# Forming the mixture's prepared weights on GpSimd instead of VectorE, in a pipeline of its own from the third pair on

### Which function is being tuned?

```python
# attention out -> x, 2304 tokens x 512
h = x @ w_in;  r = np.maximum(h, 0.0);  x = (s * (r * r) + b) @ w_out
logits = x @ w_gate;  logits = logits - logits.max();  P = np.exp(logits)
for _ in range(8):
    P /= P.sum(1, keepdims=True) + 1e-09
    P /= P.sum(0, keepdims=True) + 1e-09
    P *= N / E
for e in range(8):
    h = np.maximum(x @ w1[e], 0.0)          # w1[e]: 512 x 1024
    out += P[:, e:e + 1] * (h @ w2[e])      # w2[e]: 1024 x 512
```

### What was edited?

`pair_mix` and `pair_up_lo` (from pair 2 on), and all of `turn_mix` and `turn_lo`, move from VectorE's program to GpSimd's, where a loop over the periods runs them. ScalarE still forms the high parts: `turn_hi` of a pair moves from the beginning of the next period to the end of its own, and that of a late turn from the end of the period to its middle. In the DMA queue `put_turn` of a pair comes behind the load of the next raw w2, and that load now waits for `pair_dn_ready` too. Pairs 0 and 1 and `pair_dn_lo` stay on VectorE.

```diff
@@ SyncE
                     sp.wait_ge(turn_made, n - 2)
+                    sp.wait_ge(pair_dn_ready, max(DN_ORDER[2:n]) + 1)
...
-                if pair > 2:
-                    put_turn(TURN_ORDER.index(pair - 1))
                 if pair in LATE_TURNS:
                     load_pair_dn(2 + TURN_ORDER.index(pair))
...
-                put_pair_dn(pair)
                 if pair in LATE_TURNS:
                     put_turn(TURN_ORDER.index(LATE_TURNS[pair]))
+                put_pair_dn(pair)
                 if pair + 1 < ALL_PAIRS:
                     load_pair_dn(2 + TURN_ORDER.index(pair) + 1)
+                    put_turn(TURN_ORDER.index(pair))
@@ GpSimd (bodies of the four as before, with nc.gpsimd for nc.vector)
+            for g in range(FIRST):
+                pair = pair_up_due(g)
+                if pair:
+                    pair_mix(pair)
+                if g in LATE_TURNS:
+                    turn_mix(TURN_ORDER.index(LATE_TURNS[g]))
+                if pair:
+                    pair_up_lo(pair, 0)
+                    pair_up_lo(pair, 1)
+                if g in LATE_TURNS:
+                    turn_lo(TURN_ORDER.index(LATE_TURNS[g]))
+                if g >= 2:
+                    turn_mix(TURN_ORDER.index(g))
+                    turn_lo(TURN_ORDER.index(g))
@@ ScalarE, period(g)
-                if g > 2:
-                    turn_hi(TURN_ORDER.index(g - 1))
                 if up_due:
                     pair_up_hi(up_due, 0)
...
                 if up_due:
                     pair_up_hi(up_due, 1)
+                if g in LATE_TURNS:
+                    turn_hi(TURN_ORDER.index(LATE_TURNS[g]))
...
-                if g in LATE_TURNS:
-                    turn_hi(TURN_ORDER.index(LATE_TURNS[g]))
-                if g == FIRST - 1:
-                    turn_hi(ALL_PAIRS - 1)
+                if g >= 2:
+                    turn_hi(TURN_ORDER.index(g))
@@ VectorE, period(g)
-                if up_due:
-                    pair_mix(up_due)
...
-                if up_due:
-                    pair_up_lo(up_due, 0)
...
-                if g > 2:
-                    turn_lo(TURN_ORDER.index(g - 1))
-                if g in LATE_TURNS:
-                    turn_mix(TURN_ORDER.index(LATE_TURNS[g]))
...
-                if up_due and g > 0:
-                    pair_up_lo(up_due, 1)
...
-                if g in LATE_TURNS:
-                    turn_lo(TURN_ORDER.index(LATE_TURNS[g]))
-                if g >= 2:
-                    turn_mix(TURN_ORDER.index(g))
...
-                if g == FIRST - 1:
-                    turn_lo(ALL_PAIRS - 1)
@@ VectorE, streamed, n == 0
                         dve.wait_ge(turn_ready, ALL_PAIRS)
+                        dve.wait_ge(pair_dn_ready, ALL_PAIRS)
```

More of the change, by code:

```diff
@@ L560, in _, with pair_up_due @@
             sp.wait_ge(stored, 16 * BLOCKS)
+        def pair_up_due(g):
+            return {0: 2, 1: None, 2: 3}.get(g, g + 1 if g + 1 < ALL_PAIRS else None)
         @block.gpsimd
@@ L569, in _, with pair_mix @@
                                     base=0, pattern=[[-1, P]], channel_multiplier=1).then_inc(const_made, 1)
+            def pair_mix(k):
+                mx = mixed_first if k < PAIRS else mixed
+                w = raw_up[:, :, :].rearrange("p s (h n) -> p (s h) n", h=2)
+                pool.wait_ge(pair_up_loaded, 16 * (k + 1))
+                if k == PAIRS:
+                    pool.wait_ge(fold_ready, STEPS * ETILES)
+                if k > 0:
+                    pool.wait_ge(pair_ready, 2 * k)
+                t1, t2, t3, t4 = [mx[:, m - T3, :] for m in (T1, T2, T3, T4)]
+                nc.gpsimd.tensor_tensor(t1, w[:, 0], w[:, 2], ALU.subtract).then_inc(t1_made, 1)
+                nc.gpsimd.tensor_tensor(t3, w[:, 1], w[:, 0], ALU.subtract)
+                pool.wait_ge(t1_made, k + 1)
+                nc.gpsimd.tensor_tensor(t2, w[:, 1], t1, ALU.subtract).then_inc(t2_made, 1)
+                pool.wait_ge(t2_made, k + 1)
+                nc.gpsimd.tensor_tensor(t4, w[:, 3], t2, ALU.subtract).then_inc(t_made, 1)
@@ new lines, in pair_up_lo @@
+            def pair_up_lo(k, part):
+                pool.wait_ge(pair_hi_made, 2 * k + part + 1)
+                if part == 0:
+                    src = raw_up[:, :, :].rearrange("p s (h n) -> p (s h) n", h=2)[:, 1:]
+                else:
+                    src = (mixed_first if k < PAIRS else mixed)[:, :, :]
+                k_ = slice(0, 3) if part == 0 else slice(3, 7)
+                hi, lo = [w_pair[k % RINGS][:, k_, x, :] for x in range(2)]
+                nc.gpsimd.tensor_tensor(lo, src, hi.bitcast(F32), ALU.subtract).then_inc(pair_ready, 1)
@@ new lines, in turn_mix @@
+            def turn_mix(m):
+                w = raw_dn[:, :, :].rearrange("p s (h n) -> p s h n", h=2)
+                pool.wait_ge(pair_dn_loaded, 16 * (m + 3))
+                if m == 0:
+                    pool.wait_ge(fold_ready, STEPS * ETILES)
+                else:
+                    pool.wait_ge(turn_ready, m)
+                nc.gpsimd.tensor_tensor(turned_sums[:, 0, :], w[:, 1, 1], w[:, 1, 0], ALU.subtract).then_inc(turn_1_made, 1)
+                nc.gpsimd.tensor_tensor(turned_sums[:, 2, :], w[:, 1, 1], w[:, 0, 1], ALU.subtract)
+                pool.wait_ge(turn_1_made, m + 1)
+                nc.gpsimd.tensor_tensor(turned_sums[:, 1, :], w[:, 0, 1], turned_sums[:, 0, :],
+                                        ALU.subtract).then_inc(turn_2_made, 1)
+                pool.wait_ge(turn_2_made, m + 1)
+                nc.gpsimd.tensor_tensor(turned_sums[:, 3, :], w[:, 0, 0], turned_sums[:, 1, :],
+                                        ALU.subtract).then_inc(turn_made, 1)
@@ new lines, in turn_lo @@
+            def turn_lo(m):
+                pool.wait_ge(turn_hi_made, m + 1)
+                nc.gpsimd.tensor_tensor(turned_parts[:, :, 1, :], turned_sums[:, :, :],
+                                        turned_parts[:, :, 0, :].bitcast(F32), ALU.subtract).then_inc(turn_ready, 1)
+            for g in range(FIRST):
[12 more added lines that the diff above has]
+                    turn_lo(TURN_ORDER.index(g))
@@ L575, in dense_tiles @@
                     tile(u, t, None, 0)
-        def pair_up_due(g):
-            return {0: 2, 1: None, 2: 3}.get(g, g + 1 if g + 1 < ALL_PAIRS else None)
         def fold_steps_dense(u, t, j):
@@ L1471, in pair_dn_lo @@
                                         ALU.subtract).then_inc(pair_dn_ready, 1)
[L1473 to L1493, removed]
             def fold_sources(kk):
@@ L1660, in period @@
                 e, p = divmod(g, PAIRS)
-                up_due = pair_up_due(g)
                 def take(n):
@@ L1715, in period @@
                     take_gate(TILES - 1)
-                if g == 0:
-                    pair_up_lo(up_due, 1)
                 dve.wait_ge(block_hi_made, 4 * g + 2)
```

### Where does the old version spend its time?

One profiled execution on the slowest core, in us unless ns is written; L12 is line 12 of the kernel. 1 busy time (PEld: TensorE's weight loads), 2 busy tenths in 40 slices (PEclk: granted clock), 3 DMA queues, 4 the chain that ended last, 5 costly groups with the idle time before them and its releaser, 6 DMA issues.

```text
span 1971.1 us, 34177 instructions
## 1 busy us (share of the span) xinstructions
PE 1934.1 (98%) x12829; PEld 1855.1 (94%) x12829; DVE 1401.3 (71%) x2733; ACT 801.6 (41%) x1520; POOL 0.8 (0%) x7
## 2 busy tenths in 40 slices
PE   6999999999999999999999999999999999999999
PEld 6999999999788888888889999999999999999999
DVE  5555454456688877877767777777777777777777
ACT  4433343344444444444434344344344344344342
POOL 0000000000000000000000000000000000000000
PEclk8999999999999999999999999999999999999999
DMA  5212120046777777878798777777789777777775
GB/s 182 64 50 66 38 86 1 33 160 238 281 293 292 288 304 305 308 303 312 302 379 281 254 245 250 251 246 251 252 301 333 254 242 252 254 243 250 254 242 181
DMA packets 134291, 449.46 MB, mean 228 GB/s; under 512 B 12528, under 2 KB 12528, under 8 KB 125936
## 3 DMA queue, kind: packets, MB, share of 16 engines
q1 hardware_dynamic: 134128, 447.28, 63.5%
HBM read 308.56 MB, written 138.67 MB: 227 GB/s over the span
## 4 chain that ended last, share of the span: by engine, by line
PE 89%; DVE 5%; DMA 3%; issue 1%; ACT 1%; SPq 0%; DVEq 0%; ACTq 0%
PE ps L827 33%; PE ps L985 24%; PE ps L863 12%; PE ps L718 10%; PE ps L736 9%; DMA w_block<-blocks_out 2%; PE ps L678 1%; PE ps L657 1%; DMA raw_dn<-in_w 1%; PE ps L664 0%; DVE w_dn_pairs L1470 0%; PE ps L756 0%; DVE relu L1602 0%; DVE hid_lo L1655 0%; DMA raw_up<-in_w 0%
## 5 line engine op out<-in xcount | busy, mean ns | idle before, releaser
L985 PE MATMUL ps<-w_stages,h 128*128 128x256 f32 x4032 | 549.3, 281 | 1.1 <-DVE x_or_acc L1830 1.1
L985 PEld LDWEIGHTS ps<-w_stages,h 128*128 128x128 f32 x4032 | 532.5, 189 | 1.2 <-DVE h L1761 1.2
L1830 DVE SCALAR_TENSOR_TENSOR x_or_acc<-ps,gate,x_or_acc 128x256 f32<-128x256 f32 x648 | 299.4, 480 | 30.9 <-PE ps L985 30.9
L827 PE MATMUL ps<-xe,w_block 128*128 128x384 f32 x1536 | 308.6, 336 | 0.7 <-DMA w_block<-blocks_out 0.7
L827 PEld LDWEIGHTS ps<-xe,w_block 128*128 128x128 f32 x1536 | 257.7, 188 | 1.5 <-issue 0.8
L863 PE MATMUL ps<-w_dn_pairs,hid_hi 128*128 128x512 f32 x768 | 241.5, 395 | 7.3 <-DVE hid_lo L1655 5.0
L827 PE MATMUL ps<-xf,w_block 128*128 128x384 f32 x1152 | 232.2, 336 | 4.8 <-DMA w_block<-blocks_out 4.7
L827 PEld LDWEIGHTS ps<-xf,w_block 128*128 128x128 f32 x1152 | 193.0, 188 | 6.7 <-issue 6.6
L1761 DVE TENSOR_TENSOR h<-s,h 128x384 fp32r<-128x384 f32 x256 | 141.5, 553 | 74.0 <-ACT h L1262 74.0
L863 PEld LDWEIGHTS ps<-w_dn_pairs,hid_hi 128*128 128x128 f32 x768 | 141.3, 189 | 26.9 <-DVE w_dn_pairs L1470 5.6
L863 PE MATMUL ps<-w_dn_pairs,hid_lo 128*128 128x512 f32 x384 | 153.3, 399 | 0.0
(11 more groups left out here) (153 smaller groups left out, 2510.2 us busy)
## 6 DMA issues: line engine op xcount, KB each, us to landing
w_stages<-stages_out SPq DMA_DIRECT2D x96, 1024.0 KB, 6.8
w_block<-blocks_out SPq DMA_DIRECT2D x128, 512.0 KB, 3.7
blocks_out<-w_pair SPq DMA_DIRECT2D x32, 1792.0 KB, 7.4
w_block<-blocks_out SPq DMA_DIRECT2D x192, 256.0 KB, 5.8
stages_out<-turned_parts SPq DMA_DIRECT2D x32, 1024.0 KB, 5.0
stages_out<-w_dn_pairs SPq DMA_DIRECT2D x32, 768.0 KB, 5.4
raw_dn<-in_w SPq DMA_DIRECT2D x34, 512.0 KB, 3.7
raw_up<-in_w SPq DMA_DIRECT2D x32, 512.0 KB, 3.7
```

What stands on the lines that cost most here:

```text
L827: last = nc.tensor.matmul(bank, weights[:, c * P:(c + 1) * P], x_of(idx)[:, x, c * TILE:(c + 1) * TILE], start=(begins and c == 0 and m == ...
L985: last = nc.tensor.matmul(ps[:, at, 0:HALF], h[(2 * n + r) % RINGS][:, j, x, tokens], w_stage(j)[:, r, w, :], start=(j in (S1, A11, A12) a ...
L1830: nc.vector.scalar_tensor_tensor(out=dst, in0=ps[:, at, 0:HALF], scalar=scale, in1=dst, op0=ALU.mult, op1=ALU.add).then_inc(stage_taken, 1)
```

### How long did it take before?

| What | Value |
|---|---|
| Time, median of three | 1970.84 us |
| Profiled execution: its own time / its span | 1972.84 us / 1971.1 us |
| TensorE busy | 1934.1 us, 98% |
| VectorE busy | 1401.3 us, 71% |
| ScalarE busy | 801.6 us, 41% |
| GpSimd busy | 0.8 us, 7 instructions |
| Granted TensorE clock, mean | 0.995 |
| 560 to 700 us: TensorE / VectorE / ScalarE busy | 139.59 / 118.97 / 60.44 of 140.00 us |
| 700 to 850 us: TensorE / VectorE / ScalarE busy | 144.96 / 116.69 / 65.71 of 150.00 us |
| 850 to 970 us: TensorE / VectorE / ScalarE busy | 119.03 / 95.57 / 54.45 of 120.00 us |

### What happened to the run time?

Slower: a run takes 0.72% more time than it did.

| | before | after |
|---|---|---|
| Time, median (six runs each, same chip) | 1971.94 us (1965.18 to 1975.8) | 1984.9 us (1981.92 to 1988.22) |
| Ratio, 95% interval | | 1.0072, 1.0050 to 1.0093 |
| Span of the profiled execution | 1971.1 us | 1983.3 us |
| First copy (`p1`) of period 3 to that of period 31 | 450.49 us | 462.16 us |
| From the copy of period 31 to the end | 980.27 us | 980.76 us |

The account below looks back on a forecast made before the run. The prediction took TensorE to bound the stage of the 32 periods, with about 5.0 us to gain from relieving VectorE. It took 7 us of added cost on the 1971.94 us of before and predicted 1978 us, range 1964 to 2010.

Parts of the forecast that it names:

- relieving VectorE can give back about 5.0 us and little more: Stage of 32 periods: TensorE waits only 5.0 us for VectorE's low parts, so moving work off VectorE gains about that, 0.25%.
- the pipeline fits in most periods, barely: Period of 15.64 us: VectorE's 6.7 us of moved work fits if GpSimd needs up to 2.3 times as long; estimate 13 us.
- GpSimd holds VectorE up: c22's low part has 0.21 us slack; one small GpSimd subtraction costs up to 0.2 to 0.7 us in some periods, 0 to 20 us.
- the two late turns keep their waits of 5.0 us or add a few: Two periods with double w2 work behind one raw buffer: TensorE's waits stay at 5.0 us or grow by a few.
- 7 us taken for late turns and blocking together: Added cost taken in the forecast, after late turns' waits and GpSimd and VectorE blocking each other: 7 us.
- The way to the other side: VectorE, relieved, ends its low parts earlier, both TensorE waits of 5.0 us vanish and GpSimd keeps up: 1965 us.

### Why the prediction came out as it did

The prediction said 1978 us, in a range of 1964 to 2010, slower being likeliest. The kernel took 1984.9 us, 0.72% (0.50 to 0.93%) more than the 1971.94 us of before.

**The main cause.** In the two late periods, 17 and 21, which turn two w2 pairs instead of one (four sums and a low part for each), GpSimd's chain of two turns is too long: TensorE stands longer for the low part of c22, one of the four hidden blocks of a period, 10.9 us in all instead of 5.0. Of the 11.7 us by which the stage of the 32 periods grew in the trace, 7.3 us lie in these two periods, each taken with its follower. The chain acts in two ways. It delays the next raw w2: in period 17 its load left 10.37 us after the period's first copy instead of 6.35, and ScalarE's copy of what it brought came 2.65 us later. And it holds VectorE up, whose low parts of w2 and c22 then took 0.74 us longer together. With the late turns' subtractions put back on VectorE, and the load of raw w2 ahead of that of w1, these periods were back to 0.9 us over before, and the kernel took 1976.93 us. With the load ahead alone they gave back 3.1 us of the 7.3 (1980.27 us): raw w2 then arrived earlier than before the change, but VectorE's low part of it took 3.22 us instead of 1.22 beside GpSimd. Asking for raw w2 earlier still, by an order that let w1's sums wait, gained nothing more (1982.18 us): ScalarE, in order, then stood 3.87 us for those sums.

**The second cause.** The other 24 periods grew by 4.3 us together, periods 24 to 28 for instance from 15.64 to between 15.90 and 15.97 us, because GpSimd's four sums of w2 run beside VectorE's low parts of w2 and c22. With the sums cut to one element, these periods came back to 15.64 us, and the kernel took 1971.57 us; with the cut, the earlier load and the late turns on VectorE together, the kernel took 1969.8 us, no different from before (ratio 1.0004, interval 0.9992 to 1.0015).

**Step by step.**

- That relieving VectorE can give back about 5.0 us and little more was not contradicted. VectorE's busy time fell by 136 us and nothing of it reached the end, not even with both costs taken away (ratio 1.0004); TensorE was busy for the same 98% of the span.
- That the pipeline fits in most periods, barely, if GpSimd needs up to 2.3 times as long, was right. A pair's GpSimd instructions took 14.1 us against VectorE's 6.7, 2.1 times, and GpSimd still waited about 1.8 us for ScalarE in each turn. The subtraction of 768 elements, early in the period, took 1.85 us against 0.95, 1.94 times. The Trainium skill, "GPSIMD Engine Reference", section 3.1, gives 1.96 times for an addition of 2048 elements; the trace agrees.
- That GpSimd holds VectorE up, and that this costs 0 to 20 us because the low part of c22 has 0.21 us of slack, was right in its mechanism, and its size in the ordinary periods, 4.3 us, is inside. That it acts in the late periods too, with 0.74 us in each, was not said. In an ordinary period VectorE's low part of w2 took 1.73 us instead of 1.22, and TensorE stood 0.35 us.
- That the two late turns keep their waits of 5.0 us or add a few is the step that was mis-sized. They added 5.9 us of waiting and 7.3 us of time. The prediction counted neither the queue, where the load of raw w2 stands behind a w1 load that now waits for GpSimd and not for VectorE, nor that GpSimd's late turn falls on VectorE's low part of w2 (3.22 us instead of 1.22 where the load does come earlier). With 7 us taken for late turns and blocking together, the sum was about half of the 13.0 us measured; that the forecast still lay in its range owes to the range's width more than to the sum.
- The way to the other side, that VectorE ends its low parts earlier and both waits vanish, did not come about. VectorE does run ahead (in period 17 it stood idle for 5.30 us before its low part of w2), but what it needs there comes from the load, and the load waits, through the queue, for GpSimd.

### What carries over to other kernels?

Before work moves to a slower engine, look past the average period to the one with double work, and follow who asks for the next load there: a single raw buffer and a queue in program order pass the slower engine's delay on to the load, and part of it to the data (here the load left 4.0 us later, and the copy that uses it began 2.65 us later). Work that moves to another engine can still hold up the engine that it left: find how much slack the instructions next to it have before the bottleneck engine takes their result (0.21 us here). An order that gives one waiting engine its data sooner may only pass the wait to the next, so look at where the new wait lands before counting the gain.

### What did the hardware show that was not expected?

- A two-input VectorE subtraction that begins under a GpSimd subtraction is not slowed in proportion; it ends as if it had waited for that instruction to end: 3.22 us for 1.22, ending 1.08 us behind a GpSimd instruction of 2.35 us, and again 1.08 us behind one of 0.74 us in the ordinary period 24 (901.66 + 1.73 against 901.57 + 0.74). The Trainium skill, "SBUF — State Buffer", section "Who interferes with whom", says that a VectorE instruction with two inputs in SBUF contends with a GpSimd instruction that reads SBUF, and that the port pair which the two engines share is an exclusive lock; the trace agrees.
- A very small instruction can lose most. VectorE's addition of a constant to 18 elements per partition, one input, went from 176 to 1686 ns in the mean of seven; the one at 588.84 us ran for 1.92 us and ended 0.03 us behind a GpSimd subtraction of 2.57 us. Size is not what decides it: the reciprocal of the same 18 elements kept its 267 ns (266 after). It cost no time that the traces show: with the four sums of w2 cut it still took 1449 ns, and none of the periods with it was over 0.02 us longer than before. The rows are of the kernel before and of that after:

```profile
L1573 DVE TENSOR_SCALAR rows<-rows 128x18 f32<-128x18 f32 x7 | 1.2, 176 | 0.2
```

```profile
L1614 DVE TENSOR_SCALAR rows<-rows 128x18 f32<-128x18 f32 x7 | 11.8, 1686 | 0.2
```

- A wait of TensorE costs more than its length. The late period 17 grew from an ordinary 15.64 us to 23.49 us, by 7.85 us, with a wait of 5.46 us in it. Behind the wait six matmuls took 2.12 us that take 1.21 us otherwise, and the granted clock from 784.40 to 789.26 us was 0.50, the lower of its two levels (1.2 and 2.4 GHz). The kernel before shows the same behind its wait of 2.06 us: six matmuls took 2.06 us, and the clock from 778.71 to 782.97 us was 0.60 in the mean.
